# Order of the last two correction chains and the first tanh difference on VectorE

## The edit

At the start of a half VectorE made the three operations of one left chunk, the first tanh difference, the three operations of the other left chunk, and the second tanh difference. Now it makes the six operations of both chunks, and then the first and the second tanh difference. No other engine's instructions change, and no semaphore count.

```diff
                     for cc in range(HALF):
-                        if has2(left) and cc < 2 and not (last(n) and half == 1):
-                            quotient(left, left_c - 2 + cc)
-                            scaled(left, left_c - 2 + cc)
-                            corrected(left, left_c - 2 + cc)
+                        if has2(left) and cc == 0 and not (last(n) and half == 1):
+                            for late in (left_c - 2, left_c - 1):
+                                quotient(left, late)
+                                scaled(left, late)
+                                corrected(left, late)
                         if has1(n):
                             i = n * NC + half * HALF + cc
                             dve.wait_ge(tanh_ready, i + 1)
```

## The computation

```python
def reference(x, weight_gen, moe_w_in, moe_w_out, moe2_w_in, moe2_w_out, moe2_a, moe2_b):
    w = exp(weight_gen - max(weight_gen, -1)); w = w / (sum(w, -1) + 1e-9)
    x = einsum('bshk,bskhg->bshg', w, seven_shifted_rows_of(x))   # 8192 tokens x 192
    h = x @ moe_w_in                                              # 192 -> 2048
    x = (h - tanh(h)) @ moe_w_out                                 # 2048 -> 192
    h = x @ moe2_w_in
    P = a[0] + a[1] * h + a[2] * h**2 + a[3] * h**3
    Q = 1 + abs(b[0]) * abs(h) + abs(b[1]) * h**2
    return (P / (Q + 1e-6)) @ moe2_w_out
```

## The kernel as it stood

| Quantity | Value |
|---|---|
| Median of three runs | 1395.06 us |
| Time of the profiled execution | 1393.84 us |
| Span of the profiled execution | 1392.0 us |
| TensorE matmul busy | 1292.9 us (93%) |
| ScalarE busy | 1212.6 us (87%) |
| VectorE busy | 1148.5 us (83%) |
| GpSimd busy | 987.9 us (71%) |
| Share of the chain that ended last: GpSimd, VectorE, TensorE, ScalarE | 33%, 11%, 10%, 8% |
| TensorE, down matmuls of the second MLP (line 438): idle just before them | 39.5 us, released by VectorE line 577 |

### One profiled run, no edit

How to read it: one execution, slowest core, us unless ns; L and a number is a source line. 1 busy time by engine, 2 the same in 40 slices (tenths; PEclk the granted TensorE clock), 3 DMA queues, 4 the chain that set the end, 5 groups by cost and what they waited for, 6 DMA issues and landing times.

```text
span 1392.0 us, 20289 instructions
## 1 busy us (share of the span) xinstructions
PE 1292.9 (93%) x6016; PEld 1054.6 (76%) x6016; DVE 1148.5 (83%) x1754; ACT 1212.6 (87%) x1956; POOL 987.9 (71%) x717
## 2 busy tenths in 40 slices
PE   2999999999999999999999999999999999999977
PEld 1777877777877777877777877777778777877765
DVE  7978889787888878888787888878888787888798
ACT  3588889989899898989989899898989989899887
POOL 6697787767868677687767868677687767845532
PEclk9999999999999999999999999999999999999999
DMA  9200000000000000000000000000000000000000
GB/s 235 71 1 32 12 32 1 11 32 11 32 0 11 32 11 32 11 32 0 11 32 11 32 0 11 32 11 32 11 32 0 11 32 12 1 0 12 1 12 12
DMA packets 12256, 31.57 MB, mean 23 GB/s; under 512 B 1220, under 2 KB 7490, under 8 KB 11712
## 3 DMA queue, kind: packets, MB, share of 16 engines
q1 hardware_dynamic: 11936, 31.19, 7.1%
q10 hardware_dynamic: 288, 0.00, 0.0%
HBM read 24.89 MB, written 6.29 MB: 22 GB/s over the span
## 4 chain that ended last, share of the span: by engine, by line
issue 35%; POOL 33%; DVE 11%; PE 10%; ACT 8%; DMA 1%; POOLq 1%; ACTq 0%; SPq 0%; DVEq 0%
POOL prod L179 8%; POOL work L276 8%; POOL g_lo L261 8%; POOL mix_sum L167 7%; PE acc L438 3%; DVE work L577 2%; DVE hid L571 2%; DVE work L564 2%; ACT g L340 2%; POOL mix_sum L179 1%; DVE g L605 1%; PE hid L411 1%; ACT L340 1%; DVE work L643 1%; DMA work<-in_moe_w_in 1%
## 5 line engine op out<-in xcount | busy, mean ns | idle before, releaser
L276 POOL TENSOR_TENSOR work<-work 128x512 f32<-128x512 f32 x256 | 332.0, 1297 | 209.7 <-ACT work L368 209.2
L261 POOL TENSOR_TENSOR g_lo<-g,g_hi 128x512 fp32r<-128x512 f32 x256 | 333.3, 1316 | 174.3 <-ACT g_hi L306 173.1
L438 PE MATMUL acc<-down,work 128*128 128x192 f32 x2048 | 389.1, 333 | 39.5 <-DVE work L577 39.5
L438 PEld LDWEIGHTS acc<-down,work 128*128 128x128 f32 x2048 | 334.1, 190 | 100.7 <-DVE work L577 90.5
L411 PE MATMUL hid<-in_hi,up_hi 128*128 128x512 f32 x512 | 243.0, 475 | 31.9 <-DVE work L643 20.8
L605 DVE TENSOR_TENSOR g<-hid,g 128x512 f32<-128x512 f32 x256 | 171.2, 687 | 114.9 <-ACT g L340 113.8
L639 DVE TENSOR_TENSOR work<-work,hid 128x512 f32<-128x512 f32 x256 | 174.7, 682 | 90.8 <-ACT work L368 90.1
L340 ACT ACTIVATE g<-hid 128x512 f32<-128x512 f32 x256 | 149.8, 597 | 83.4 <-PE hid L415 77.5
L363 ACT ACTIVATE work<-hid,neg 128x512 f32<-128x512 f32 x256 | 197.2, 770 | 15.0 <-PE hid L415 14.7
L413 PE MATMUL hid<-in_hi,up_lo 128*128 128x512 f32 x512 | 204.1, 399 | 0.0
L415 PE MATMUL hid<-in_tail,up_tail_lo 128*128 128x512 f32 x512 | 203.9, 398 | 0.0
(11 more groups left out here) (77 smaller groups left out, 1903.0 us busy)
## 6 DMA issues: line engine op xcount, KB each, us to landing
x_rows<-in_x SPq DMA_DIRECT2D x14, 960.0 KB
out<-res SPq DMA_DIRECT2D x16, 384.0 KB, 2.3
work<-in_moe_w_in SPq DMA_DIRECT2D x2, 1024.0 KB, 9.5
work<-in_moe_w_in SPq DMA_DIRECT2D x4, 512.0 KB, 12.6
taps<-in_weight_gen SPq DMA_DIRECT2D x16, 112.0 KB, 2.0
work<-in_moe_w_out SPq DMA_DIRECT2D x1, 1536.0 KB, 19.2
down<-in_moe_w_out SPq DMA_DIRECT2D x1, 1536.0 KB, 9.8
x_rows<-in_x SPq DMA_DIRECT2D x1, 768.0 KB
```

Source lines behind the costliest of these rows:

```text
L261: nc.gpsimd.tensor_tensor(g1_lo[:, cc, :], g1[:, cc % G_SLOTS, :], g1_hi[:, cc, :].bitcast(F32), ALU.subtract).then_inc(lo1_ready, 1)
L276: nc.gpsimd.tensor_tensor(quad[:, jj % W_SLOTS, :], quad[:, jj % W_SLOTS, :], lin[:, jj % A_SLOTS, :], ALU.add).then_inc(q_ready, 1)
L438: mm = nc.tensor.matmul(acc2[:, t // 2, t % 2 * D:(t % 2 + 1) * D], acts[:, t * P:(t + 1) * P], down2[:, c, :], start=(c == 0 and t % 2 == ...
```

## Expected

At the start of each half the path was taken to run through VectorE, whose last correction chain TensorE awaits. 29 x 0.56 = 16 us, taken at nine tenths, gave 14.5 us gained: 1380.5 us, range 1375 to 1389 us.

## On the chip

Faster: a run takes 1.4% less time than it did.

The kernel takes 1376.14 us (median of four runs, 1375.61 to 1376.82) against 1395.49 us before, beside which it was timed: a ratio of 0.9861 with a 95% interval of 0.9844 to 0.9878. The profiled execution took 1375.61 us, with a span of 1373.8 us.

The account below looks back on a forecast made before the run.

Parts of the forecast that it names:

- the path runs through the chain, the down matmuls and the fourth hidden tile: Start of each half: TensorE waits for VectorE's last correction chain, then down matmuls, fourth hidden tile and fourth tanh follow.
- only part of the chain's 1.08 us counts: Last chunk's chain ends 1.08 us earlier, but TensorE is free for the down matmuls only at 748.23 us: 0.56 us gained.
- The sum per boundary: At each of 29 boundaries between halves the fourth tanh moves up by 0.56 us: 29 x 0.56 = 16 us.
- The tenth taken off: The 16 us over all 29 boundaries were taken at nine tenths: 14.5 us.
- The price, the late first difference: First tanh difference starts at about 747.6 instead of 746.00 us; third tanh slips 0.4 us, absorbed by less than 0.1 us.
- The strongest way to a slower kernel: Late first difference holds ScalarE's in-order queue, third tanh's 0.4 us not absorbed: 12 us added, 1407 us; slower 0.04.

## Review

### Why the prediction was right, and which term was too small

The forecast was a gain of 14.5 us, to 1380.5 us; measured were 19.35 us, to 1376.14 us, near the lower end of the range of 1375 to 1389 us. The main cause of the outcome is TensorE's in-order stream: at 29 starts of a half (the boundaries below) it no longer stops for VectorE's last correction chain, the three operations that finish a chunk of the second MLP, before the down matmuls of the last left chunk, and the fourth hidden tile and all that follows in the half comes 0.67 us earlier. It is shown by a run that kept VectorE's new order whole and only made TensorE wait there for the second tanh difference: it took 1398.93 us, against 1394.65 us for the kernel before beside it, so that all of the gain was gone, and its third and fourth hidden tiles started 3.25 us apart, against 3.13 us before the change and 2.46 us after it.

- **That the path runs through the chain, the down matmuls and the fourth hidden tile: right.** 29 of TensorE's 74 waits for correction chains are gone, and the first part of a half is shorter by 0.65 us of 13.96 us, while the second part kept its length to 0.03 us, so at most 29 x 0.03 = 0.9 us was given back later.
- **That only part of the chain's 1.08 us counts, because TensorE is still busy with the third hidden tile: right.** The gap that closed measured 0.57 us (forecast 0.56 us). Moving the chain's end back by 0.40 us, with the first difference put in front of its last operation, left the time at 1374.85 us, no measurable difference: the chunk was still ready in time for its first weight load to run 0.13 us ahead of its matmul.
- **The sum per boundary: too small.** The forecast priced the closed gap alone. The chunk is loaded into TensorE as weights, and a wait for it also exposes the first weight load: the down matmuls took 1.27 us from their start to the next tile when that load started with its matmul, 1.22 us where it ran 0.05 us ahead, and 1.17 us where it ran 0.13 us or more ahead. That is 0.10 us more at each boundary, 29 x 0.10 = 2.9 us. A run in which TensorE also waited for the first tanh difference, and so was released 0.10 us too late, shows the term: the matmuls took 1.27 us again, and the time was 1381.73 us, 5.6 us above the kernel after, where the lateness alone would have been 29 x 0.10 = 2.9 us.
- **The tenth taken off: not borne out.** 29 x 0.56 us was cut from 16.2 to 14.5 us without a cause being named, and no loss of that size shows: with both terms the sum is 29 x 0.67 = 19.4 us, and measured were 19.35 us. That they agree to a tenth is chance, since the interval leaves 17.0 to 21.8 us and the two profiled executions differ by 18.2 us.
- **The price, the late first difference: right, by a narrow margin.** The cast waits 1.92 us, and the third tanh starts 1.96 us behind its tile's start instead of 1.58 us, close to the 0.4 us that were forecast. But in the halves that also cast the first MLP's output ScalarE reaches the fourth tanh just when TensorE delivers its tile (1.50 us after that tile's start; 1.49 us in the run with the early difference, where TensorE released it). The strongest way to a slower kernel, 1407 us if the third tanh's delay were not absorbed, did not come.
- **VectorE's idle time: not the cause.** It fell by 19.7 us before the differences, as much as the kernel gained. But with the new order kept and TensorE made to wait it was 117.7 us, above the 114.9 us of before: these waits follow TensorE's tiles.

What stays open: the down matmuls and the fourth hidden tile behind them were released together in every run, so how much a reordering of the two on TensorE would give is not known. TensorE also still stops at each of the 29 boundaries for the first left chunk's chain, by 0.64 us at its matmuls; what that stop is worth no run shows.

### What to carry to other kernels

Where a bottleneck engine takes its work in program order, a helper engine should serve it in the order of its deadlines: a result that TensorE was waiting for stood behind one that could start 1.57 us later, measured from the third hidden tile's start, at no cost that shows, and exchanging them gave 1.4% without any change of work. Size such a gain from starts on the waiting engine, the gap that closes up to where that engine would be busy anyway, and read the weight loads' rows beside the matmuls', since a late operand that is loaded as weights costs its load too. A fall of idle time on the helper that equals the gain proves nothing: delay the waiting engine alone, and see whether the gain stays.

### What the runs showed of the hardware that was not expected

- A late weight operand costs more than its lateness: the group of eight down matmuls took 1.27 us from its start to the next tile when its first weight load had waited (0.84 us or 0.36 us alike) and started together with its matmul, and 1.17 us when the load ran 0.22 us ahead under the matmul before it. With the load 0.05 us ahead it took 1.22 us; a load that was held back and still ran 0.13 us ahead cost nothing (1.16 us).
- The wait shown at the matmuls was too small. At a boundary it read 0.40 us while the starts give 0.57 us, and in the run that released TensorE 0.10 us late it read nothing, while the weight loads' row showed 0.36 us. The Trainium skill ("Perfetto Trace Analysis", section "Tensor Engine Instruction (MATMUL, LD_WEIGHTS)") says that TensorE's end times in a profile are estimated and not observed; the traces agree, with the 0.17 us between the two readings.
